# A fused attention and mixture kernel on one core: zero rows cleared by GpSimd, transposes of 112 columns, input loads asked for operand by operand

## The chip, the cores and the metric

The kernel runs on one core of a Trainium2 chip. A core has TensorE (PE; its weight loads are the separate row PEld in the profile), VectorE (DVE), ScalarE (ACT), GpSimd (POOL) and SyncE (SP), which here only issues DMAs and waits. The metric is the device time of one execution in microseconds; lower is better.

## The reference, cut to what matters

All inputs are float32. r, k, v and w have shape (4, 8, 768, 48): 4 batches, 8 heads, 768 tokens, 48 numbers per head. The first stage is a linear attention with a decaying state; the second a soft mixture of 8 experts with 4 slots each; the third a two-layer network with a squared ReLU.

```python
for t in range(S):                       # attention, for each batch and head
    cur = u * k[t] (outer) v[t]
    y[t] = r[t] @ (state + cur)
    state = w[t][:, None] * state + k[t] (outer) v[t]
x = y as (3072, 384)
logits = x @ phi; d = softmax over tokens; c = softmax over slots
slots = d.T @ x; each expert: relu(slots @ w1[e]) @ w2[e]
x = c @ slot_out
out = relu(x @ w_in) ** 2 @ w_out
```

The change touches the attention stage alone.

## The kernel before

The 32 (batch, head) pairs are worked through in `ROUNDS` = 8 rounds of four heads. A round has two pairs of heads, s = 0 and s = 1; a pair's two heads lie side by side in the partition direction, head 0 in rows 0 to 47 and head 1 in rows 64 to 111 (`TOK` = 112 rows in all, `HB` = 64). Rows 48 to 63 are padding, and rows 112 to 127 of the turned tiles belong to no head.

*Inputs.* r, k and w of a pair come into `nat[s]` (tokens in partitions, six blocks of 112 numbers for each of the three operands x: 0 is r, 1 is k, 2 is w). `load_nat` (L280) issues 12 DMAs from SP's queue for one pair: 3 operands, 2 heads, 2 halves, 72 KB each. `load_v` (L288) loads v in 2 DMAs. `nat[s]` is single: the next round's data may come only when TensorE has turned the present ones. `turn_input` (L379) transposes three blocks on TensorE (L387) into one of two PSUM banks `tbank`, and counts `t_full`; ScalarE copies them out (`input_out`, L716, the activations at L713) into `wl` (w), `rt` and `rk` (r and k, partly scaled by u), and counts `t_evac`. `T_ORDER` (L41) has 12 such turns per round: w of s = 0 and of s = 1 (two halves each), then r and k of s = 0, then r and k of s = 1. `t_use` numbers them, so a wait for `t_full` at `t_use[...] + 1` is a wait for one turn.

A transpose at L387 takes 128 columns of `nat` where a block has 112: the last 16 are the first 16 of the next block, or, after the last, a tail of `nat` that VectorE zeroes at L920. The turned bank has 128 rows; ScalarE reads the first 112.

*Levels.* A round has six levels of small matmuls on TensorE (`level`, L419, matmuls at L442, 48 each), for s = 0 and 1 in turn. Between them VectorE merges results by mask (`merge`, L979, L997), and multiplies by w (`update`, L965, L976). TensorE's order in a round is written out in L480 to L518: level 0 for both pairs; `turn_k` (transposes at L400) and `k_times_v` (L415) of the round before; level 1, level 2; turns 0 to 3 of the next round's inputs; level 3; `y_near` and `y_far` of the round before for s = 0 (L459, L475); then turns 4 to 11, two at a time between levels 3, 4 and 5; and `y_near`, `y_far` for s = 1. ScalarE also issues, from its own queue, the loads of expert weights `w1` (`load_w1`, 1.5 MB each, one in each of rounds 0 to 3, the rest in the last).

*SP's order.* In the opening both pairs' inputs, v and `phi` (L292 to L296). Then for rounds 1 and 2 `load_nat` of a pair when its last turn (k, second half) is done (L298, L303, L305). In round rd from 1 on (L307): wait for `y_mm[0]`, load v for s = 0; then for each pair wait for the last turn of round rd + 1's inputs and issue the 12 loads for round rd + 2 (L312, L313); then wait for `y_mm[1]`, load v for s = 1.

*The opening.* GpSimd writes the identity `ident` and index tiles (L356 to L363), seven operations counted by `pool_const`. VectorE runs 25 memsets (`MEMSETS`): the gaps and the tail of `nat` (L920, L923), `aa` (L925), `kv` (L926), rows 96 to 127 of `rt`, `rk0`, `rk1`, `rk2` for both pairs (L928, eight memsets of 32 partitions by 1536 elements), `w_scan` (L929) and `ybank` (L931). Then it makes masks and `comb` (L934 to L947). Each of the 39 operations counts `dve_const`; `DVE_CONSTS` is 39. TensorE waits for all 39 before the first turn (L384), and so do ScalarE before the first copy (L784) and VectorE before its first real work (L949). TensorE makes one small transpose of u earlier (L370).

Lines 547 onward are the mixture stage and the last network; nothing of them changes.

Of the kernel before, what the change touches and what calls it, by code (L numbers as in the profile page):

```python
# [13 lines left out]
def fused_kernel(nc, r, k, v, w, u, phi, w1, w2, w_in, w_out, out, debug=None):  # L14
    B, H, S, D = r.shape
    P = 128
# [21 lines left out]
    r_v, k_v, w_v = (a.rearrange("b h (g p i) d -> (b h) p g i d", p=P, i=2) for a in (r, k, w))  # L38
    v_v = v.rearrange("b h (i p) d -> (b h) p i d", p=P)
# [4 lines left out]
    t_use, t_out = {}, []  # L44
# [15 lines left out]
    with ctx:  # L60
        def sb(name, shape, dt=F32, c=ctx):
            return c.enter_context(nc.sbuf_tensor(name, shape, dt))

        def sem(name):
            return ctx.enter_context(nc.semaphore(name))
# [23 lines left out]
        ident = sb("ident", [P, P])  # L89
# [5 lines left out]
        phi_sb = sb("phi_sb", [P, KB, SL])  # L95
# [6 lines left out]

        att = ExitStack()
        sb("w1_early", [P, W1_EARLY, KB, FF], c=att)
        nat = [sb(f"nat{s}", [P, 3, PER * TOK + HB - D], c=att) for s in range(2)]
        rt = [sb(f"rt{s}", [P, 2, S], c=att) for s in range(2)]
        rk2 = [sb(f"rk2_{s}", [P, 2, S], c=att) for s in range(2)]
        rk0 = [sb(f"rk0_{s}", [P, 2, S], c=att) for s in range(2)]
# [65 lines left out]
        v_loaded = sem2("v_loaded")  # L174
        pool_const = sem("pool_const")
        dve_const = sem("dve_const")
        u_turned = sem("u_turned")
        u_copied = sem("u_copied")
        t_full = sem("t_full")
# [95 lines left out]
        @block.sync  # L275
        def _(sp):
            sp.dma_start(u_nat[:, 0:D], u).then_inc(u_loaded, 16)
            sp.dma_start(u_nat[:, HB:HB + D], u).then_inc(u_loaded, 16)

            def load_nat(rd, s):  # L280
                for x in (2, 0, 1):
                    for h in range(2):
                        dst = nat[s][:, x, 0:PER * TOK].rearrange("p (g i n) -> p g i n", i=2, n=TOK)
                        src = (r_v, k_v, w_v)[x][rd * 4 + 2 * s + h]
                        for i in range(2):
                            sp.dma_start(dst[:, :, i, HB * h:HB * h + D], src[:, :, i]).then_inc(nat_loaded[s][x], 16)

            def load_v(rd, s):  # L288
                for h in range(2):
                    sp.dma_start(v_tok[s][rd % (1 + s)][:, :, h, :], v_v[rd * 4 + 2 * s + h]).then_inc(v_loaded[s], 16)  # L290

            for s in range(2):  # L292
                load_nat(0, s)
            for s in range(2):
                load_v(0, s)
            sp.dma_start(phi_sb[:], phi.rearrange("(q p) n -> p q n", p=P)).then_inc(phi_loaded, 16)  # L296
            for s in range(2):
                sp.wait_ge(t_full, t_use[0, s, 1, 1] + 1)  # L298
                load_nat(1, s)
            load_v(1, 1)  # L300
            for rd in range(ROUNDS):
                if rd == 0:
                    sp.wait_ge(t_full, t_use[1, 0, 1, 1] + 1)  # L303
                    load_nat(2, 0)
                    sp.wait_ge(t_full, t_use[1, 1, 1, 1] + 1)  # L305
                    load_nat(2, 1)
                elif rd < ROUNDS - 1:  # L307
                    sp.wait_ge(y_mm[0], rd)
                    load_v(rd, 0)
                    if rd < ROUNDS - 2:  # L310
                        for s in range(2):
                            sp.wait_ge(t_full, t_use[rd + 1, s, 1, 1] + 1)  # L312
                            load_nat(rd + 2, s)  # L313
                    sp.wait_ge(y_mm[1], rd)
                    load_v(rd + 1, 1)
            sp.wait_ge(y_mm[0], ROUNDS - 1)
            load_v(ROUNDS - 1, 0)
            sp.wait_ge(y_mm[1], ROUNDS - 1)
            if debug is not None:
                for s in range(2):  # L320
                    sp.wait_ge(y_evac[s], 2 * ROUNDS)
                sp.dma_start(debug, X[:].rearrange("p a b c -> p (a b c)")).then_inc(stored[0], 16)
                sp.wait_ge(stored[0], 16)

            after_attention(sp)
            sp.dma_start(w2_lo[:, 3], w2_v[:, 3]).then_inc(w2_lo_loaded, 16)
            sp.wait_ge(logit_mm, 2)
            sp.dma_start(w2_lo[:, 0:3], w2_v[:, 0:3]).then_inc(w2_lo_loaded, 16)
            sp.wait_ge(slot_mm, 1)
            sp.dma_start(w_in_sb[:], w_in.rearrange("(k p) n -> p k n", p=P)).then_inc(w_in_loaded, 16)  # L330
            sp.wait_ge(up_mm, 2)
            for i in range(4):
                for e in range(NE // 2):
                    sp.dma_start(w2_hi[:, e, 2 * i:2 * i + 2], w2_v[:, NE // 2 + e, 2 * i:2 * i + 2])\
                        .then_inc(w2_hi_loaded[i], 16)
# [12 lines left out]
            with sp.Fori(0, GROUPS // 2) as gg:  # L348
                for par in range(2):
                    store(gg * 2 + par, par)  # L350
            for par in range(2):
                sp.wait_ge(stored[par], 16 * GROUPS // 2)

        @block.gpsimd
        def _(pool):
# [7 lines left out]
            pool.affine_select(out=ident[:], in_=ident[:], compare_op=ALU.not_equal, fill=1.0, base=0,  # L363
                               pattern=[[-1, P]], channel_multiplier=1).then_inc(pool_const, 1)

        @block.tensor
        def _(pe):
            pe.wait_ge(u_loaded, 32)
# [10 lines left out]
            def turn_input(rd, s, x, half):  # L379
                use = t_use[rd, s, x, half]  # L380
                bank = bank_for(use)
                pe.wait_ge(nat_loaded[s][x], 64 * (rd + 1))
                if rd == 0:
                    pe.wait_ge(dve_const, DVE_CONSTS)  # L384
                for g in range(3):
                    at = (2 * g + half) * TOK
                    last = nc.tensor.transpose(bank[:, g * P:(g + 1) * P], nat[s][:, x, at:at + P], ident[:])  # L387
                last.then_inc(t_full, 1)

            def turn_inputs(rd, first, count):  # L390
# [13 lines left out]
            def k_times_v(rd, s):  # L404
                pe.wait_ge(t_evac, t_out[t_use["k", rd, s, 1]])
                pe.wait_ge(v_loaded[s], 32 * (rd + 1))
                if s == 0 and rd > 0:
                    pe.wait_ge(y_evac[1], 2 * rd)
                if s == 1:
                    pe.wait_ge(kv_evac[0], 2 * (rd + 1))  # L410
                for c in range(NC - 1):
                    i, par = divmod(c, 2)
                    rows = slice(C * par, C * par + C)
                    for h, (a, b) in enumerate(HEADS):
                        last = nc.tensor.matmul(ybank[a:b, 512 * par + i * D:512 * par + (i + 1) * D],  # L415
                                                k_tok[s][rows, i, a:b], v_tok[s][rd % (1 + s)][rows, i, h, :], start=True, stop=True)
                last.then_inc(kv_mm[s], 1)
# [292 lines left out]
        def _(act):  # L710
# [70 lines left out]
                src = src.rearrange("p q s -> p (q s)").unsqueeze(1).to_broadcast([HB, B, 4])  # L781
                nc.scalar.activation(u_col[a:b].rearrange("p (n f) -> p n f", f=4), src, ACT.Copy).then_inc(u_copied, 1)
            act.wait_ge(u_copied, 2)
            act.wait_ge(dve_const, DVE_CONSTS)  # L784
            inputs_out(0, 0, 12)
            for rd in range(ROUNDS):
                ahead = rd < ROUNDS - 1
# [129 lines left out]
        @block.vector  # L917
        def _(dve):
            for s in range(2):
                nc.vector.memset(nat[s][:, :, PER * TOK:], 0.0).then_inc(dve_const, 1)  # L920
                for x in range(3):
                    gaps = nat[s][:, x, 0:PER * TOK].rearrange("p (n t) -> p n t", t=TOK)[:, :, D:HB]
                    nc.vector.memset(gaps, 0.0).then_inc(dve_const, 1)  # L923
                for b in range(2):
                    nc.vector.memset(aa[b][s][:], 0.0).then_inc(dve_const, 1)  # L925
                nc.vector.memset(kv[s][:], 0.0).then_inc(dve_const, 1)  # L926
                for tile in (rt[s], rk0[s], rk1[s], rk2[s]):
                    nc.vector.memset(tile[96:P], 0.0).then_inc(dve_const, 1)  # L928
                nc.vector.memset(w_scan[s][:, :, 0], 0.0).then_inc(dve_const, 1)  # L929
            dve.wait_ge(u_copied, 2)  # L930
            nc.vector.memset(ybank[:], 0.0).then_inc(dve_const, 1)  # L931
# [221 lines left out]


POOL_CONSTS = 7
MEMSETS = 25
DVE_CONSTS = MEMSETS + 14


# [21 lines left out]
```

## Time and profile before

| what | us |
|---|---|
| median of 3 runs | 602.36 |
| the three runs | 591.55, 602.36, 605.16 |
| the profiled execution's own time | 597.78 |
| its span in the profile | 596.0 |
| granted clock of TensorE, mean | 0.892 |

The profile is of one execution. Its span (first to last instruction) is 1.8 us less than the time of that execution. The start times of rows count from the span's start. Attention takes the span up to about 305 us, the mixture up to about 365 us, the last network the rest. A granted clock of 1.00 is 2.4 GHz and 0.50 is 1.2 GHz.

### The profile page before, as it was taken

The numbers are of one execution on the slowest core, as the hardware profiler recorded it, in microseconds if no ns is written. First come the engines' busy times: TensorE is split into PE (matmuls) and PEld (weight loads), VectorE is DVE, ScalarE is ACT, GpSimd is POOL, SyncE is SP. The second block draws the span as 40 slices with busy tenths as digits, with TensorE's granted clock in tenths as the row PEclk, the third lists the DMA queues.
The fourth block names the chain that finished last, engine by engine and source line by source line (L and its number), as shares of the span: only waits on it lengthen the run. The fifth ranks groups of instructions, "written<-read, shape, count | busy, mean of one in ns | idle before, by whom it ended". The sixth has DMA issues, their size and how long they took to land.

```text
span 596.0 us, 20917 instructions
## 1 busy us (share of the span) xinstructions
PE 509.0 (85%) x9002; PEld 454.0 (76%) x9002; DVE 345.2 (58%) x593; ACT 283.9 (48%) x593; POOL 1.2 (0%) x11
## 2 busy tenths in 40 slices
PE   0377688988898896868887886999999999999996
PEld 0266677977787785767763345999999999999996
DVE  7687666677666675874425315755555555555553
ACT  1245353454435262622431315766666565656653
POOL 0000000000000000000000000000000000000000
PEclk9997968598958667995798997999999999999999
DMA  6268535565616144136339993010101010101011
GB/s 114 48 133 190 156 69 99 156 116 141 117 37 109 37 84 82 24 111 253 108 108 338 393 329 106 1 41 2 40 1 41 1 41 0 40 0 40 3 39 40
DMA packets 119796, 56.37 MB, mean 95 GB/s; under 512 B 102944, under 2 KB 116256, under 8 KB 119328
## 3 DMA queue, kind: packets, MB, share of 16 engines
q1 hardware_dynamic: 116512, 42.54, 28.6%
q10 hardware_dynamic: 3200, 12.58, 5.8%
q8 instruction: 69, 1.13, 0.8%
q14 instruction: 15, 0.12, 0.1%
HBM read 50.38 MB, written 4.72 MB: 92 GB/s over the span
## 4 chain that ended last, share of the span: by engine, by line
PE 51%; DVE 3%; issue 2%; ACT 1%; ACTq 0%; DVEq 0%
PE bank L677 11%; PE bank L678 11%; PE bank L679 11%; PE bank L667 4%; PE bank L616 2%; PE bank L593 2%; PE ybank L459 2%; PE lbank L442 2%; PE ybank L475 1%; PE bank L529 1%; PE bank L575 1%; DVE rk L976 1%; PE bank L553 1%; PE tbank L400 1%; PE bank L571 0%
## 5 line engine op out<-in xcount | busy, mean ns | idle before, releaser
L677 PE MATMUL bank<-wo_high,h_high 128*128 128x384 f32 x384 | 130.0, 338 | 2.1 <-DVE h_low L1141 1.9
L678 PE MATMUL bank<-wo_low,h_high 128*128 128x384 f32 x384 | 129.4, 337 | 0.0
L679 PE MATMUL bank<-wo_high,h_low 128*128 128x384 f32 x384 | 129.3, 337 | 0.0
L442 PE MATMUL lbank<-rk 64*64 64x32 f32 (+1 forms) x3840 | 89.8, 242 | 27.2 <-issue 22.5
L442 PEld LDWEIGHTS lbank<-rk 64*64 64x64 f32 (+1 forms) x3840 | 79.3, 160 | 41.5 <-issue 35.9
L1139 DVE CAST h_high<-h_sq 128x384 fp32r<-128x384 f32 x128 | 46.0, 359 | 97.7 <-PE bank L679 88.9
L997 DVE COPY_PREDICATED aa<-masks,lbank 128x384 f32<-128x384 int32 (+1 forms) x80 | 59.2, 749 | 73.6 <-PE lbank L442 73.3
L886 ACT ACTIVATE h_relu<-bank 128x384 f32<-128x384 f32 x128 | 62.9, 492 | 75.4 <-PE bank L667 75.1
L387 PE MATMUL tbank<-ident,nat 128*128 128x128 f32 x288 | 60.4, 363 | 25.1 <-DVE comb L947 20.4
L976 DVE TENSOR_TENSOR rk<-rk,wl 112x768 f32<-112x768 f32 x80 | 76.0, 956 | 2.5 <-PE lbank L442 2.5
L677 PEld LDWEIGHTS bank<-wo_high,h_high 128*128 128x128 f32 x384 | 72.9, 190 | 3.3 <-issue 2.9
L1141 DVE TENSOR_TENSOR h_low<-h_sq,h_high 128x384 fp32r<-128x384 f32 x128 | 71.5, 559 | 4.4
L678 PEld LDWEIGHTS bank<-wo_low,h_high 128*128 128x128 f32 x384 | 73.0, 190 | 0.0
L679 PEld LDWEIGHTS bank<-wo_high,h_low 128*128 128x128 f32 x384 | 72.9, 190 | 0.0
L890 ACT ACTIVATE h_sq<-h_relu 128x384 f32<-128x384 f32 x128 | 67.4, 527 | 4.1
L387 PEld LDWEIGHTS tbank<-ident,nat 128*128 128x128 f32 x288 | 43.8, 185 | 30.9 <-issue 23.0
L667 PE MATMUL bank<-c_st,m_st 128*128 (+1 forms) x126 | 42.4, 337 | 0.4 <-ACT h_relu L886 0.4
L713 ACT ACTIVATE wl<-tbank 112x384 f32<-112x384 f32 x32 | 16.3, 530 | 50.3 <-PE tbank L387 49.4
L775 ACT ACTIVATE xs<-ybank 128x288 f32<-128x288 f32 x32 | 11.4, 408 | 53.0 <-PE ybank L475 53.0
L459 PE MATMUL ybank<-v_tok,aa 64*64 64x48 f32 x768 | 31.7, 245 | 0.0
L459 PEld LDWEIGHTS ybank<-v_tok,aa 64*64 64x64 f32 x768 | 30.0, 162 | 0.7 <-issue 0.3
L713 ACT ACTIVATE rt<-tbank,u_col 112x384 f32<-112x384 f32 x32 | 19.6, 612 | 13.4 <-PE tbank L387 12.8
(120 smaller groups left out, 450.8 us busy)
## 6 DMA issues: line engine op xcount, KB each, us to landing
w_sb<-in_moe_w_dram ACTq DMA_DIRECT2D x8, 1536.0 KB, 7.7
w_hi<-in_moe_w_dram SPq DMA_DIRECT2D x16, 384.0 KB, 9.0
nat<-in_w_dram SPq DMA_DIRECT2D x64, 72.0 KB, 2.4
nat<-in_r_dram SPq DMA_DIRECT2D x64, 72.0 KB, 2.4
nat<-in_k_dram SPq DMA_DIRECT2D x64, 72.0 KB, 2.4
v_tok<-in_v_dram SPq DMA_DIRECT2D x32, 144.0 KB, 3.0
w_lo<-in_moe_w_dram SPq DMA_DIRECT2D x1, 4608.0 KB, 16.3
out_dram<-o_sb SPq DMA_DIRECT2D x8, 576.0 KB, 3.0
```

The costliest lines, as they stand in the source:

```text
L387: last = nc.tensor.transpose(bank[:, g * P:(g + 1) * P], nat[s][:, x, at:at + P], ident[:])
L442: last = nc.tensor.matmul(dst, src[a:b, 1, t0:t0 + rows], mov, start=True, stop=True)
L459: last = nc.tensor.matmul(ybank[rows, at:at + D], aa[rd % 2][s][rows, PER * h + i, :], v_tok[s][rd % (1 + s)][rows, i, h, :], start=(i == ...
L667: nc.tensor.matmul(h_bank[fb % 2][:, 0:GT * P], m_st[:, fb * P:(fb + 1) * P], c_st[:, bass.ds(g * (GT * P), GT * P)], start=True, stop=Tru ...
L677: nc.tensor.matmul(acc, hi, wo_high[:, fb, :], start=(fb == 0), stop=False)
L678: nc.tensor.matmul(acc, hi, wo_low[:, fb, :], start=False, stop=False)
L679: last = nc.tensor.matmul(acc, lo, wo_high[:, fb, :], start=False, stop=(fb == NF - 1))
L886: nc.scalar.activation(h_relu[fb % 2][:], h_bank[fb % 2][:, 0:GT * P], ACT.Relu).then_inc(relu_done, 1)
L890: nc.scalar.activation(h_sq[fb % 2][:], h_relu[fb % 2][:], ACT.Square).then_inc(sq_done, 1)
L976: nc.vector.tensor_tensor(scaled_half(rk[rd % 3][s], m), scaled_half(rk[rd % 3][s] if lv else rt[s], m), by, ALU.mult).then_inc(updated[s], 1)
L997: nc.vector.copy_predicated(dst, mask, data).then_inc(merged[s], 1)
L1141: nc.vector.tensor_tensor(h_low[i][:], h_sq[i][:], h_high[i][:].bitcast(F32), ALU.subtract)\
```

## The change

1. In the opening GpSimd, after its seven constants, clears rows 96 to 127 of the eight tiles `rt`, `rk0`, `rk1`, `rk2`, each memset waiting for the one before; VectorE no longer does. ScalarE waits for these eight (`rows_zero`) and no longer for `dve_const` before its first copy.
2. TensorE's first turns wait for the six memsets of gaps in `nat` (`pad_done`), which VectorE now runs first. The wait for `dve_const` is in the first `k_times_v`. VectorE's own wait stays. `MEMSETS` is 9, `DVE_CONSTS` 23.
3. The transposes at L387 take 112 columns and write 112 rows; the tail of `nat` and its memsets go.
4. SP asks for each operand separately: the loads of operand x wait for the last turn of that x, not of the whole pair. They are still issued as one run of 12 per pair, in the order w, r, k, and the place of the run among the loads of v is the same. In the opening the inputs come in the order w of s = 0, w of s = 1, r and k of s = 0, r and k of s = 1. A last wait for `y_mm[1]` goes.

```diff
-        nat = [sb(f"nat{s}", [P, 3, PER * TOK + HB - D], c=att) for s in range(2)]
+        nat = [sb(f"nat{s}", [P, 3, PER * TOK], c=att) for s in range(2)]
...
+            for s, x in ((0, 2), (1, 2), (0, 0), (0, 1), (1, 0), (1, 1)):
+                for h in range(2):
+                    load_nat(0, s, x, h)
...
+            def next_nat(rd, s, x, h):
+                if rd < ROUNDS:
+                    if h == 0:
+                        sp.wait_ge(t_full, t_use[rd - 1, s, x, 1] + 1)
+                    load_nat(rd, s, x, h)
+
+            def whole_nat(rd, s):
                 for x in (2, 0, 1):
                     for h in range(2):
+                        next_nat(rd, s, x, h)
...
             for s in range(2):
-                sp.wait_ge(t_full, t_use[0, s, 1, 1] + 1)
-                load_nat(1, s)
-            load_v(1, 1)
+                whole_nat(1, s)
+            for h in range(2):
+                load_v(1, 1, h)
             for rd in range(ROUNDS):
-                if rd == 0:
-                    sp.wait_ge(t_full, t_use[1, 0, 1, 1] + 1)
-                    load_nat(2, 0)
-                    sp.wait_ge(t_full, t_use[1, 1, 1, 1] + 1)
-                    load_nat(2, 1)
-                elif rd < ROUNDS - 1:
+                if rd > 0:
                     sp.wait_ge(y_mm[0], rd)
-                    load_v(rd, 0)
-                    if rd < ROUNDS - 2:
-                        for s in range(2):
-                            sp.wait_ge(t_full, t_use[rd + 1, s, 1, 1] + 1)
-                            load_nat(rd + 2, s)
+                    for h in range(2):
+                        load_v(rd, 0, h)
+                for s in range(2):
+                    whole_nat(rd + 2, s)
+                if rd > 0 and rd < ROUNDS - 1:
                     sp.wait_ge(y_mm[1], rd)
-                    load_v(rd + 1, 1)
-            sp.wait_ge(y_mm[0], ROUNDS - 1)
-            load_v(ROUNDS - 1, 0)
-            sp.wait_ge(y_mm[1], ROUNDS - 1)
+                    for h in range(2):
+                        load_v(rd + 1, 1, h)
...
+            pool.wait_ge(pool_const, POOL_CONSTS)
+            for n, tile in enumerate(rt + rk0 + rk1 + rk2):
+                if n:
+                    pool.wait_ge(rows_zero, n)
+                pool.memset(tile[96:P], 0.0).then_inc(rows_zero, 1)
...
                 if rd == 0:
-                    pe.wait_ge(dve_const, DVE_CONSTS)
+                    pe.wait_ge(pad_done, 6)
                 for g in range(3):
                     at = (2 * g + half) * TOK
-                    last = nc.tensor.transpose(bank[:, g * P:(g + 1) * P], nat[s][:, x, at:at + P], ident[:])
+                    last = nc.tensor.transpose(bank[0:TOK, g * P:(g + 1) * P], nat[s][:, x, at:at + TOK], ident[:])
...
+                if rd == 0:
+                    pe.wait_ge(dve_const, DVE_CONSTS)
...
-            act.wait_ge(dve_const, DVE_CONSTS)
+            act.wait_ge(rows_zero, 8)
...
             for s in range(2):
-                nc.vector.memset(nat[s][:, :, PER * TOK:], 0.0).then_inc(dve_const, 1)
-                for x in range(3):
-                    gaps = nat[s][:, x, 0:PER * TOK].rearrange("p (n t) -> p n t", t=TOK)[:, :, D:HB]
-                    nc.vector.memset(gaps, 0.0).then_inc(dve_const, 1)
+                for x in (2, 0, 1):
+                    gaps = nat[s][:, x].rearrange("p (n t) -> p n t", t=TOK)[:, :, D:HB]
+                    nc.vector.memset(gaps, 0.0).then_inc(pad_done, 1)
+            for s in range(2):
...
-                for tile in (rt[s], rk0[s], rk1[s], rk2[s]):
-                    nc.vector.memset(tile[96:P], 0.0).then_inc(dve_const, 1)
...
-MEMSETS = 25
+MEMSETS = 9
```

## Rows read from the trace of the kernel before

**Rows 1.** The page: busy time, granted clock and DMA share in 40 slices.

```profile
PE 509.0 (85%) x9002; PEld 454.0 (76%) x9002; DVE 345.2 (58%) x593; ACT 283.9 (48%) x593; POOL 1.2 (0%) x11
...
PEclk9997968598958667995798997999999999999999
DMA  6268535565616144136339993010101010101011
```

**Rows 2.** Timeline of the opening: start us, us, engine, line, operation, [idle before].

```profile
0.75 0.20 POOL L356 MEMSET ident<- 128x128 f32 x1 [0.29 <-POOLq L1170]
...
1.41 0.10 POOL L361 MEMSET u_nat<- 8x16 f32 x1
1.48 0.28 POOL L363 TENSOR_SCALAR_AFFINE_SELECT ident<-ident 128x128 f32<-128x128 f32 x1
...
5.46 1.34 DVE L928 MEMSET rk<- 32x1536 f32 x1 [0.27 <-issue]
...
22.78 0.36 DVE L947 TENSOR_REDUCE comb<-ident 128x32 f32<-128x128 f32 x1
...
23.29 4.25 PE L387 MATMUL tbank<-ident,nat 128*128 128x128 f32 x18 [20.41 <-DVE comb L947]
24.29 1.07 ACT L713 ACTIVATE wl<-tbank 112x384 f32<-112x384 f32 x2 [20.99 <-PE tbank L387]
```

**Rows 3.** Timeline of the opening, SP's queue: first and last load of inputs.

```profile
1.56 1.99 SPq L286 DMA_DIRECT2D nat<-in_w_dram  x4
...
12.09 2.08 SPq L286 DMA_DIRECT2D nat<-in_k_dram  x4
```

**Rows 4.** The tile nat: time from issue to landing.

```profile
DMA to landing us min/median/max: 1.8/2.4/6.9
```

**Rows 5.** Timeline: the first level of round 0.

```profile
32.01 0.93 PE L442 MATMUL lbank<-rt 64*64 64x64 f32 x48
```

**Rows 6.** Stretches, one a round: rounds 0, 3, 5, 7 (busy, clock, DMA share, GB/s).

```profile
32.00:53.90 21.90, 16.45 (x617) 13.95 (x616) 18.75 (x27) 10.47 (x23) 0.00 (x0) 0.93 0.79 181
...
123.00:153.50 30.50, 25.55 (x914) 22.48 (x907) 22.33 (x30) 14.92 (x34) 0.00 (x0) 0.89 0.57 128
...
187.40:222.20 34.80, 30.44 (x919) 27.23 (x912) 22.31 (x30) 15.14 (x34) 0.00 (x0) 0.71 0.38 70
...
254.30:286.60 32.30, 24.55 (x881) 22.61 (x872) 18.19 (x23) 7.46 (x18) 0.00 (x0) 0.68 0.49 168
```

**Rows 7.** Who waited for whom, PE, 24 to 290 us: total, times, longest.

```profile
PE lbank L442 <- issue: 23.5, 19, 3.1
```

**Rows 8.** Timeline: three of these waits, in rounds 1, 5 and 7.

```profile
76.14 0.85 PE L442 MATMUL lbank<-rk 64*64 64x32 f32 x21 [3.05 <-issue]
...
196.06 0.59 PE L442 MATMUL lbank<-rk 64*64 64x32 f32 x26 [2.36 <-issue]
...
263.30 0.90 PE L442 MATMUL lbank<-rk 64*64 64x32 f32 x49 [1.59 <-issue]
```

**Rows 9.** DMA queues, 24 to 290 us: the queue of instructions (packets, MB, share).

```profile
q8 instruction: 55, 0.90, 1.4%
```

**Rows 10.** Timeline: a w1 load; first nat and last v load issued around round 4's end.

```profile
68.70 0.37 ACTq L232 DMA_DIRECT2D w_sb<-in_moe_w_dram  x1
...
179.20 1.97 SPq L286 DMA_DIRECT2D nat<-in_w_dram  x4
...
193.91 1.61 SPq L290 DMA_DIRECT2D v_tok<-in_v_dram  x2
```

**Rows 11.** Timeline: six transposes of inputs and six of k, at clock 1.00, then 0.50.

```profile
38.85 0.88 PE L387 MATMUL tbank<-ident,nat 128*128 128x128 f32 x6
...
124.61 0.79 PE L400 MATMUL tbank<-ident,rk 112*128 112x112 f32 x6
...
166.38 1.54 PE L387 MATMUL tbank<-ident,nat 128*128 128x128 f32 x6
...
286.60 1.38 PE L400 MATMUL tbank<-ident,rk 112*128 112x112 f32 x6
```

More of the change, by code:

```diff
@@ L176, in fused_kernel @@
         dve_const = sem("dve_const")
+        pad_done = sem("pad_done")
+        rows_zero = sem("rows_zero")
         u_turned = sem("u_turned")
@@ L278, in _, with load_nat, load_v @@
             sp.dma_start(u_nat[:, HB:HB + D], u).then_inc(u_loaded, 16)
-            def load_nat(rd, s):
+            def load_nat(rd, s, x, h):
+                dst = nat[s][:, x].rearrange("p (g i n) -> p g i n", i=2, n=TOK)
+                src = (r_v, k_v, w_v)[x][rd * 4 + 2 * s + h]
+                for i in range(2):
+                    sp.dma_start(dst[:, :, i, HB * h:HB * h + D], src[:, :, i]).then_inc(nat_loaded[s][x], 16)
+            def load_v(rd, s, h):
+                sp.dma_start(v_tok[s][rd % (1 + s)][:, :, h, :], v_v[rd * 4 + 2 * s + h]).then_inc(v_loaded[s], 16)
@@ new lines, in _ @@
+            for s, x in ((0, 2), (1, 2), (0, 0), (0, 1), (1, 0), (1, 1)):
[3 more added lines that the diff above has]
+                for h in range(2):
+                    load_v(0, s, h)
+            sp.dma_start(phi_sb[:], phi.rearrange("(q p) n -> p q n", p=P)).then_inc(phi_loaded, 16)
+            def next_nat(rd, s, x, h):
[3 more added lines that the diff above has]
+                    load_nat(rd, s, x, h)
@@ L281, in load_nat @@
+            def whole_nat(rd, s):
                 for x in (2, 0, 1):
                     for h in range(2):
[L283 to L290, printed above, removed]
@@ L292, in _ @@
-            for s in range(2):
-                load_nat(0, s)
-            for s in range(2):
-                load_v(0, s)
-            sp.dma_start(phi_sb[:], phi.rearrange("(q p) n -> p q n", p=P)).then_inc(phi_loaded, 16)
-            for s in range(2):
-                sp.wait_ge(t_full, t_use[0, s, 1, 1] + 1)
-                load_nat(1, s)
-            load_v(1, 1)
-            for rd in range(ROUNDS):
-                if rd == 0:
-                    sp.wait_ge(t_full, t_use[1, 0, 1, 1] + 1)
-                    load_nat(2, 0)
-                    sp.wait_ge(t_full, t_use[1, 1, 1, 1] + 1)
-                    load_nat(2, 1)
-                elif rd < ROUNDS - 1:
-                    sp.wait_ge(y_mm[0], rd)
-                    load_v(rd, 0)
-                    if rd < ROUNDS - 2:
-                        for s in range(2):
-                            sp.wait_ge(t_full, t_use[rd + 1, s, 1, 1] + 1)
-                            load_nat(rd + 2, s)
+                        next_nat(rd, s, x, h)
@@ L316, in _ @@
-            sp.wait_ge(y_mm[0], ROUNDS - 1)
-            load_v(ROUNDS - 1, 0)
-            sp.wait_ge(y_mm[1], ROUNDS - 1)
+                    for h in range(2):
+                        load_v(rd + 1, 1, h)
             if debug is not None:
@@ L919, in _ @@
             for s in range(2):
-                nc.vector.memset(nat[s][:, :, PER * TOK:], 0.0).then_inc(dve_const, 1)
-                for x in range(3):
-                    gaps = nat[s][:, x, 0:PER * TOK].rearrange("p (n t) -> p n t", t=TOK)[:, :, D:HB]
-                    nc.vector.memset(gaps, 0.0).then_inc(dve_const, 1)
+                for x in (2, 0, 1):
+                    gaps = nat[s][:, x].rearrange("p (n t) -> p n t", t=TOK)[:, :, D:HB]
+                    nc.vector.memset(gaps, 0.0).then_inc(pad_done, 1)
+            for s in range(2):
                 for b in range(2):
```

## The prediction

> **What bounds the kernel now.** I read the page first. TensorE is busy 509.0 of 596.0 us, the next engine, VectorE, 345.2, and GpSimd 1.2 [rows 1]. The last network and the mixture are untouched, so I looked only at the first 305 us. The slices of granted clock there show TensorE falling toward half speed in the middle of almost every round, while after slice 25 the clock stays near full.
>
> Then the timeline of the opening. TensorE does nothing useful until 23.29, idle for 20.41 us, and what ends the wait is `comb`, VectorE's last constant, at 22.78 for 0.36 us. The inputs are not what it waits for: SP issues the last of them from 12.09 to 14.17 [rows 3], and one lands 2.4 us after its issue in the median [rows 4], so all are there at about 16.6. VectorE's chain of constants bounds the opening. Eight of its pieces are memsets of 32x1536 that take 1.34 us and 0.27 of issue between them, 1.61 each, 12.9 us in all [rows 2]. ScalarE's first copy is at 24.29 [rows 2], the first level at 32.01 [rows 5], so from the first copy to the first level it is 7.72 us.
>
> Then one stretch per round. A round lasts 30.5 to 34.8 us. Round 5, with the clock at 0.71, is the longest of those shown at 34.80, round 3 at 0.89 takes 30.50 with as much work, and TensorE's busy time goes from 25.55 to 30.44 between them [rows 6]. So a round is bound by TensorE where the clock is low.
>
> Last, the waits. TensorE's largest is for nothing that the profile names ("issue"), 23.5 us in 19 pieces before L442 alone, the longest 3.1 [rows 7]. One of 3.05 ends at 76.14, after a 1.5 MB load was issued at 68.70 [rows 8, 10]. The queue of instructions moved 55 packets of 0.90 MB in these 266 us, some 16 KB each [rows 9], which is about the size of TensorE's instruction stream. I read these waits as instructions that come late, behind data in the same 16 DMA engines when there is data (196.06, wait 2.36, while the run of loads that began at 179.20 ended only with v at 193.91), but not only then: round 7 loads no inputs and has one of 1.59 [rows 8, 10].
>
> **The change part by part.**
>
> *GpSimd's eight memsets.* No row shows GpSimd clearing 1536 elements. A memset of 16 elements takes it 0.10 and one of 128 elements 0.20 [rows 2], so 112 elements cost 0.10, 0.89 ns each, and 1536 would take 1.46 us. Lower end: VectorE's 1.34 with no gap. Upper end: twelve times the whole 0.20, 2.4, with 0.3 for each wait, 2.7. I take 1.46 and VectorE's gap of 0.27 for the wait between them, 1.73, as the rows of the engine itself are the nearest. Eight are 13.8 us. They start when GpSimd's last constant is done, 1.48 + 0.28 = 1.76, so `rows_zero` is full at about 15.6 (12.5 by the lower end, 23.4 by the upper).
>
> *TensorE's and ScalarE's earlier start.* VectorE's six gap memsets are done in the first 2 us. TensorE turns the first two banks when w of s = 0 has landed: the first issue run ends at 3.55, and 2.4 more is about 6. Then it waits for ScalarE. ScalarE's first copy is at 15.6, against 24.29: 8.7 us earlier. From there the chain to the first level is the same 7.72 us, at 23.3. It is not held by loads: the last operand is there at 16.6, and its turns come in the last quarter of this chain. VectorE's constants, with 12.9 us of memsets gone, end at about 10.3, before ScalarE's second copy, so VectorE's own wait costs nothing; if that cover went, `w_pairs` would be late by as much. v, in the same queue as before, is wanted only in round 1. Gain of the opening: 8.7 us; ends 11.8 and 0.9. Nothing is queued behind GpSimd's new waits, as it does nothing else in the kernel. Behind ScalarE's wait stand its copies, and behind these TensorE's third turn.
>
> *112 columns.* The moving operand is `ident`, still 128 columns; only the stationary side and the rows written get narrower. Six transposes of inputs take 0.88 at full clock and 1.54 at half. Six of k, with 128 stationary columns but 112 moving ones, take 0.79 and 1.38 [rows 11]. That is 15 and 27 ns less each, close to what two passes of 16 moving columns take at 2.4 and 1.2 GHz. So the moving side explains what the rows show, and the narrower stationary side I cost at nothing. Ends: 0, and what the k rows save, 288 x 0.015 to 0.027, 4.3 to 7.8 us, of which only the part with TensorE on the path counts, say 4. Against a loss nothing is added: same count of instructions.
>
> *SP's waits.* The 144 KB of each operand is asked for as soon as that operand is turned. In a round the run of 12 began at 179.20, after k of s = 0 was turned, and went on until v at 193.91 [rows 10]. In the changed kernel w can be issued right behind v of s = 0, some 5 us earlier, and the run ends about 5 us earlier, near the round's end at 187.4. SP's waits are three per pair and not one, but the same queue of 12 and 2 follows, and nobody waits for the inputs before the next round's level 2, so the transfers themselves are hidden either way. What they can change is the instructions that come late: fewer at the start of a round, more where a w1 load runs. Ends: the 23.5 us of such waits fall to one of 1.59 in each of eight rounds, a gain of 10.8; or the loads meet the w1 loads, a loss of 11 (worked out below). I take a gain of 0.5, nearest to the fact that round 7, without such loads, is at 32.30 no quicker than the others [rows 6].
>
> The Trainium skill, "Runtime: NRT & Kernel Launch", section on instruction fetch mechanics, says that an engine's sequencer fetches its own instructions in blocks of 16 KB and that crossing a block's boundary is mostly hidden. By that rule SP's part would be worth nothing and the sum 0.5 us higher. The packets agree with the block's size; the 23.5 us of waits [rows 7] speak against their being hidden here.
>
> *Sum.* 8.7 + 0.5 + 0 = 9.2 us off. The profiled execution took 597.78 (span 596.0 and 1.8 around it), so 588.6 by it. It lies 4.6 below the median of the runs, 602.36, by which it would be 593.2. The runs spread over 13.6 us, so I cannot say which is the kernel's usual time, and take the middle: 591.
>
> **The rivals.**
>
> *GpSimd is slow.* A memset takes 2.4 to 2.7 us, alone or because VectorE's memsets and GpSimd's hold each other up. `rows_zero` is full at 20 or later. For it: no row of that size. Against it: 0.10 for 112 elements. Opening gain 1 to 4, time 597.
>
> *The clock falls in the opening.* TensorE would work at 6 us, stop until 15, and go on at half speed. For it: rounds show the clock low after waits of 2 to 3 us that follow busy stretches [rows 1, 8]. Against it: before 23.29 TensorE had been idle for 20 us after one transpose, and slices 1 and 2 stand at 9 [rows 1]. At half speed the 16.45 us of busy TensorE in round 0, at 0.93 [rows 6], would take up to 30, of which gaps hide some 5; if it lasts for half the round, 4 us are lost. Time 595. The Trainium skill, "TensorE: Matmul & The Clock Gate", section on the HAM clock gate, says that idleness halves the clock and activity restores it. By that rule this rival is what happens. The rows of rounds agree, the opening before does not.
>
> *Instructions come in time.* The loads leave the start of rounds, the late instructions shrink there, and with them the falls of the clock. Rounds 1, 2, 4 and 5 come near round 3's 30.50, some 3 to 4 us each for two or three of them. Against it: round 7. Time 581.
>
> *Loads meet loads (the other side).* The w1 loads of rounds 0 to 3 are issued when the inputs are now asked for, or shortly before (68.70, the second of them). The wait for instructions grows there, and the clock falls in the rounds that had kept it: round 3 goes from 30.50 to round 5's 34.80, by 4.3; I allow 3 for one more round and 4 for round 0, whose clock was 0.93, 11 in all [rows 6]. It decides only if all of these fall: 597.8 - 8.7 + 11 = 600.1, 604.7 by the median.
>
> **How the numbers follow.** Forecast 0.50, slow GpSimd 0.13, the clock in the opening 0.12, instructions in time 0.15, loads meeting loads 0.10. The predicted time is 591, the forecast's. The range reaches up over slow GpSimd and the opening's clock to 601 and down to 581, that is, into the third rival; it holds also the 13.6 us between runs, of which a median of three keeps about half. A difference of over 2%, 12 us, is about what a measurement of this kernel can tell from no change. Below 590.3 lie all of the third rival and a good third of the forecast's chance, given the spread of the runs: faster 0.36. Over 614 lies only a part of the fourth with bad luck in the runs: slower 0.05. The same: 0.59.
>
> **What the profile afterwards would show.** Eight POOL memsets of 32x1536 from 1.8, about 1.73 apart, the last done at 15 to 16. The first L387 at about 6, ScalarE's first copy at 15.6, the first level at 23.3. PEclk at 9 in the first three slices. Six transposes of inputs still at 0.88 and 1.54. In a middle round the first `nat` load a few us after `y_far` of s = 0 and the last before or at the round's end. The "issue" waits of L442 near 23 us, rounds of 30 to 35 us, and the mixture's start some 9 us earlier than 305. Wrong would be: memsets over 2.4 us apart; a low clock between 15 and 45 us; transposes shortened by 15 ns or more; or a sum of rounds 1 to 7 that moves by more than 5 us, which would say that SP's part outweighs the opening.

## The result, and the profile afterwards

The changed kernel takes 588.05 us in the median of 10 runs (582.84 to 592.82), the kernel before 602.23 (591.55 to 608.29, 10 runs). The ratio is 0.9844, 95% interval 0.9777 to 0.991: faster by 9.4 us, surely by 5, and not surely by 2%. The medians lie 14.2 us apart; a ratio here compares only the quicker executions of the two kernels, so it is not the quotient of the medians. Two more executions of the changed kernel, the profiled one and one of 575.55 us, are not among the ten. The forecast was 591.

The profiled execution took 586.83 us, the one of the kernel before 597.78. Its page, in the parts that answer to [rows 1]:

```profile
span 585.0 us, 20916 instructions
...
PE 509.3 (87%) x9002; PEld 452.7 (77%) x9002; DVE 334.0 (57%) x583; ACT 283.2 (48%) x593; POOL 12.2 (2%) x19
...
PEclk9958579698889985865998998999999999999999
DMA  6884453638445351172259973010101010101001
```

TensorE's work is the same, VectorE has 11.2 us less, GpSimd 11.0 more, and the span is 11.0 us shorter. The timeline of the opening, to be held against [rows 2] and [rows 5]:

```profile
1.81 2.80 POOL L376 MEMSET rt<- 32x1536 f32 x2
...
4.67 8.52 POOL L376 MEMSET rk<- 32x1536 f32 x6
...
5.35 1.50 PE L399 MATMUL tbank<-ident,nat 128*112 128x128 f32 x6 [2.55 <-issue]
...
13.29 0.90 ACT L727 ACTIVATE wl<-tbank 112x384 f32<-112x384 f32 x2 [10.07 <-POOL rk L376]
...
13.85 3.02 PE L399 MATMUL tbank<-ident,nat 128*112 128x128 f32 x12 [7.00 <-ACT wl L727]
...
22.27 2.64 PE L456 MATMUL lbank<-rt 64*64 64x64 f32 x96
```

Six memsets take 8.52 us, 1.42 each. ScalarE's first copy waits for the last of them, at 13.29 instead of 24.29. The first level is at 22.27 instead of 32.01, 9.74 us earlier. From the first copy to the first level it is now 8.98 us and was 7.72: TensorE's transposes follow each other at 0.25 us here. The tile `nat` in two stretches of the kernel before, 23.2 to 26.3 and 28 to 32, and in the changed one from 13.8 to 22.2 (duration in ns, min/median/max), shows why:

```profile
L387 PE MATMUL tbank<-ident,nat x12: 421/421/476, 23.3 to 26.0; 128*128 128x128 f32 x12
...
L387 PE MATMUL tbank<-ident,nat x18: 272/273/330, 28.2 to 31.8; 128*128 128x128 f32 x18
```

```profile
L399 PE MATMUL tbank<-ident,nat x30: 421/421/463, 13.8 to 21.9; 128*112 128x128 f32 x30
```

421 ns is what such a transpose takes where the clock is recorded at 0.50 and 273 where it is at 1.00. The kernel before left the low clock at 26.8 us, in the middle of its chain, where its record of the clock has its first entry. The changed one has the low clock through the whole chain, and its record begins at 24.6. Before the first entry both pages show the clock as full. Three stretches of the changed kernel show what followed in round 0:

```profile
24.60:27.90 3.30, 2.11 (x116) 1.76 (x108) 3.17 (x4) 0.00 (x0) 0.00 (x0) 1.00 0.65 108
28.00:45.00 17.00, 16.71 (x367) 14.64 (x368) 12.45 (x21) 6.47 (x14) 0.00 (x0) 0.50 0.82 198
45.10:46.30 1.20, 1.20 (x58) 0.98 (x56) 1.20 (x3) 1.15 (x3) 0.00 (x0) 1.00 0.78 136
```

The clock rose at 24.6, fell again at 28.0, during a wait of 1.13 us for VectorE, and came back at 45.0.

The stretches, one a round, of the changed kernel, rounds 0, 3, 5, 6 and 7, and the sum of all eight, against [rows 6]:

```profile
22.30:46.30 24.00, 22.43 (x617) 19.78 (x616) 18.20 (x27) 9.78 (x20) 0.00 (x0) 0.64 0.80 177
...
118.60:148.00 29.40, 24.90 (x913) 21.37 (x907) 22.16 (x30) 14.66 (x34) 0.00 (x0) 0.94 0.58 131
...
178.20:206.90 28.70, 22.72 (x915) 19.83 (x910) 22.19 (x30) 14.55 (x34) 0.00 (x0) 1.00 0.45 83
206.90:243.50 36.60, 31.81 (x917) 28.34 (x912) 22.52 (x31) 15.19 (x34) 0.00 (x0) 0.67 0.23 43
243.50:276.60 33.10, 25.16 (x877) 23.18 (x869) 18.16 (x22) 7.48 (x18) 0.00 (x0) 0.65 0.48 164
sum 254.30, PE 211.83 PEld 187.56 DVE 172.29 ACT 107.41 POOL 0.00; mean PE 26.48 PEld 23.45 DVE 21.54 ACT 13.43 POOL 0.00
```

Of these, round 5 lasts 28.70 us at full clock and round 6 36.60 at 0.67, with nearly the same work. The eight together take 254.3 us and took 254.6 before (32.0 to 286.6). But they are not alike one by one: rounds 0 and 1 take 24.0 and 38.3 us and took 21.9 and 35.2, and the later ones make up for it. So in these two executions nearly all of the gain up to the end of attention is the 9.74 us of the opening, and the mixture's logits begin at 299.14 instead of 308.69. The last 1.4 us of the 11.0 come in the later stages, where nothing was changed.

The waits for "issue", TensorE, 16 to 280 us, against [rows 7]:

```profile
PE lbank L456 <- issue: 22.9, 15, 3.7
PE ybank L429 <- issue: 5.2, 3, 2.0
```

They are as large as before (23.5 at the level matmuls). The two traces bear out the prediction's reading of these waits. Each of the 14 unnamed waits over 1 us in the rounds of the kernel before, and of the 15 in the changed one, ended 1.2 to 1.7 us after a 16 KB packet of the instruction queue had landed, while such packets come 4.7 us apart. They also stand where the clock falls: all nine falls in the rounds of the kernel before, and six of seven in the changed one, came during such a wait or at most 2.5 us after it; the seventh is the one at 28.0. That the waits bring the falls about is likely by this, but no run here tested it.

### The profile page after: what moved, and what is told of

Read it like the earlier page. It is cut to its first block, busy times and chain, and to the rows that moved or that the text cites. A ratio compares the mean times of both kernels' runs of the same rounds, so it can differ in the third digit from the quotient of the medians.

```text
span 585.0 us, 20916 instructions
## 1 busy us (share of the span) xinstructions
PE 509.3 (87%) x9002; PEld 452.7 (77%) x9002; DVE 334.0 (57%) x583; ACT 283.2 (48%) x593; POOL 12.2 (2%) x19
## 3 DMA queue, kind: packets, MB, share of 16 engines
q8 instruction: 69, 1.13, 0.8%
## 4 chain that ended last, share of the span: by engine, by line
PE 58%; issue 3%; DVE 2%; ACT 2%; ACTq 0%; DVEq 0%
PE bank L691 12%; PE bank L692 11%; PE bank L693 11%; PE lbank L456 4%; PE bank L681 4%; PE ybank L473 2%; PE bank L630 2%; PE bank L607 2%; PE ybank L489 2%; PE tbank L399 1%; PE bank L543 1%; PE tbank L412 1%; PE ybank L429 1%; PE bank L589 1%; PE bank L567 1%
## 5 line engine op out<-in xcount | busy, mean ns | idle before, releaser
L456 PEld LDWEIGHTS lbank<-rk 64*64 64x64 f32 (+1 forms) x3840 | 80.9, 163 | 36.9 <-issue 31.9
L399 PE MATMUL tbank<-ident,nat 128*112 128x128 f32 x288 | 61.0, 366 | 13.9 <-ACT wl L727 7.0
L399 PEld LDWEIGHTS tbank<-ident,nat 128*112 128x112 f32 x288 | 42.8, 176 | 21.0 <-ACT wl L727 7.9
L789 ACT ACTIVATE xs<-ybank 128x288 f32<-128x288 f32 x32 | 11.4, 408 | 54.0 <-PE ybank L489 54.0
```

Source lines behind the costliest of these rows:

```text
L399: last = nc.tensor.transpose(bank[0:TOK, g * P:(g + 1) * P], nat[s][:, x, at:at + TOK], ident[:])
L456: last = nc.tensor.matmul(dst, src[a:b, 1, t0:t0 + rows], mov, start=True, stop=True)
```

## The experiments

Theory A: the gain is the opening's, from ScalarE's earlier first copy. Theory B: a good part comes from SP's separate waits or from the narrower transposes. Each recorded expectation below has an A and a B of its own. Each kernel is compared with the kernel before on the same chip.

**1. The opening alone** (the kernel before with parts 1 and 2 of the change and the new order of the first loads, which was not run by itself; the tail of `nat` counts `pad_done` too):

```diff
-                    pe.wait_ge(dve_const, DVE_CONSTS)
+                    pe.wait_ge(pad_done, 8)
...
-            act.wait_ge(dve_const, DVE_CONSTS)
+            act.wait_ge(rows_zero, 8)
```

> The kernel before with the opening's part of the change alone: GpSimd clears the rows, the waits at the opening are split, the first loads come in the new order; transposes stay at 128 columns and SP's later loads wait for the whole pair. Theory A (the gain is the opening's): first level at 22.3 us as in the changed kernel, total 9 us under the kernel before, ratio about 0.985. Theory B (SP's separate waits or the narrower transposes carry a good part): first level at 22.3 too, but the total only some 4 us under, ratio about 0.993.

Measured: first level at 22.36, median 586.85 against 601.46, ratio 0.976 (0.9702 to 0.9817). That is 11 to 18 us, against B as expected there, and in its middle more than the first comparison gave for the whole change. On the same chip the whole change gave 0.9701 (experiment 4), some 3.5 us more than this, though the intervals overlap. The 11 to 18 us are also more than the 9.7 us by which the first level comes earlier. What makes up the rest stays open: in its profile the rounds from first level to the last `turn_k` take 254.1 us, as in both others.

**2. SP's waits alone:**

```diff
-                sp.wait_ge(t_full, t_use[0, s, 1, 1] + 1)
-                load_nat(1, s)
+                whole_nat(1, s)          # waits for each operand's own last turn
```

> The kernel before with SP's separate waits for the later loads alone (opening, transposes and the order of the first loads as before). Theory A: the loads start some 5 us earlier in each round, first level at 32.0, total within 2 us of the kernel before. Theory B: 4 us or more under it, because instructions for TensorE come late less often at the start of rounds (the issue waits before the level matmuls fall from 23.5 to under 18 us). Theory C (loads meet the expert weights): 4 us or more over it.

Measured: 593.62 against 601.46, ratio 0.9926 (0.9869 to 0.9983), a gain of 1 to 8 us. In its profile the first level came 1.3 us later, at 33.32, as the low clock lasted through its opening (transposes of 421 ns up to 33.0, the first entry of the clock at 36.5). So SP's part is worth something, and more likely 4 us than 0.5; the difference between experiments 4 and 1 is of that size too. The waits that B named do not prove its reason: they are 18.0 us before the level matmuls here, but 18.1 in the first experiment, which has the old waits, and 22.9 in the changed kernel, which has the new ones. They differ that much between executions.

**3. Narrow transposes alone:**

```diff
-                    last = nc.tensor.transpose(bank[:, g * P:(g + 1) * P], nat[s][:, x, at:at + P], ident[:])
+                    last = nc.tensor.transpose(bank[0:TOK, g * P:(g + 1) * P], nat[s][:, x, at:at + TOK], ident[:])
```

> The kernel before with the input transposes narrowed to 112 stationary columns alone (the zeroed tail stays, unused). Theory A (the moving side sets the pace): six transposes take 0.88 and 1.54 us as before, total the same within 1 us. Theory B (the weight load is in the path): 0.80 and 1.46, total 3 to 4 us less.

Measured: 598.65 against 601.46, ratio 0.998 (0.9889 to 1.0072). The tile `nat` in this kernel, over the whole span:

```profile
L387 PEld LDWEIGHTS tbank<-ident,nat x288: 130/166/217, 23.3 to 252.8; 128*112 128x112 f32 x144
L387 PE MATMUL tbank<-ident,nat x288: 272/417/462, 23.3 to 252.9; 128*112 128x128 f32 x144
```

The weight load is shorter (130 at least, 137 before), the matmul is not: 272 and 417 ns, 269 and 417 before. The load is hidden behind it. The interval of the total does not exclude B's 3 to 4 us of gain; the rows do not show any. Its round 0 took 23.9 us at a clock of 0.64, behind the old opening: the changed opening is not needed for a low clock in round 0.

**4. The changed kernel once more.**

> The changed kernel once more, with a profile of another execution. If the difference of the rounds between the two kernels is chance of the single execution, its round lengths differ from the first profile's by 2 to 4 us in single rounds, with falls of the clock in other places, while the first level stays at 22.3. If the change itself sets them, the rounds agree within 0.5 us. Total about 588.

Measured: 584.0 against 601.46, ratio 0.9701 (0.9641 to 0.9761). First level at 22.30. Rounds of 24.1, 38.1, 34.5, 29.9, 30.8, 32.1, 36.8 and 31.5 us: round 5 is 3.4 longer than in the first profile, round 7 is 1.6 shorter, and one wait of 2.93 us stands at 38.2, where there was none. Rounds 0 to 3 and 6 agree within 0.5 us. So some single rounds are a matter of the execution, and rounds 0 and 1 of this kernel came out long in both profiles. The interval does not touch that of the first comparison (0.9777 to 0.991), although the kernel is the same: sessions on different chips differ by more than such an interval says.

**5. ScalarE waits for four memsets:**

```diff
-            act.wait_ge(rows_zero, 8)
+            act.wait_ge(rows_zero, 4)        # and for 8 before round 1's copies
```

> The changed kernel, but ScalarE's first copies wait for four of GpSimd's memsets (rt and rk0, all that round 0 writes), and for all eight only before round 1's copies. The four are done at 1.8 + 4 x 1.42 = 7.5 us. Theory A (GpSimd's chain bounds the changed opening, the loads come next): first copy at 7.6, the last operand lands at about 16.6, first level at about 18.2 instead of 22.3, 4 us less than the changed kernel. Theory B (the loads already bound it): first level stays at 22.

Measured: first copy at 7.56, first level at 17.53, 4.7 us earlier than in the changed kernel, but 585.96 us, ratio 0.9761 (0.9699 to 0.9823), no better than it. TensorE's waits, 17 to 46 us, name the first place where the gain goes:

```profile
PE tbank L399 <- DMA nat<-in_w_dram: 3.5, 1, 3.5
```

Round 0 now lasts 26.2 us. In it w of s = 1 for round 1 is issued at 24.3, behind r and k of s = 0, and lands after its turn is due. That is the run per pair of heads, which the change kept. The clock is at 0.50 from 29.3 to 43.0, too, and experiment 12 separates the two.

**6. TensorE kept busy in the opening:**

```diff
             turn_inputs(0, 0, 2)
+            for n in range(32):
+                nc.tensor.transpose(lbank[0][:, P * (n % 4):P * (n % 4) + P], ident[:], ident[:])
             turn_inputs(0, 2, 10)
```

> The changed kernel, with 32 transposes of the identity into an unused PSUM bank between TensorE's second and third input turn, so that it does not stand idle from 6.9 to 13.9 us. Theory A (the opening runs at half speed because TensorE works in pieces there, though the record of the clock says 1.00): six transposes take 0.9 and not 1.5 us after the first copy, the first level is at 21.0 instead of 22.3 and the 96 matmuls of level 0 take 1.7 and not 2.6 us; total 2 to 4 us less. Theory B (the speed has another cause, such as cold weights or ScalarE's copies): nothing moves, or the extra transposes delay the third turn.

Measured: 585.31, ratio 0.9785 (0.9723 to 0.9846). The timeline of TensorE:

```profile
6.77 4.53 PE L496 MATMUL lbank<-ident 128*128 128x128 f32 x32
13.87 0.94 PE L399 MATMUL tbank<-ident,nat 128*112 128x128 f32 x6 [2.56 <-ACT wl L730]
...
16.66 2.38 PE L399 MATMUL tbank<-ident,nat 128*112 128x128 f32 x9 [0.35 <-ACT rk L730]
```

The first eight extra transposes still take 421 ns each. Then the clock rises, at 8.6 us, where its record begins, and the others take 273 ns; the next six after the pause are quick too, 0.94 against 1.50. At 15.4 the clock falls: nine take 2.38 us. The first level comes at 21.62, half of the 1.3 us expected. So the slow transposes come from the low clock, as A says. The cure holds only for 1.5 us, and the total does not show it.

**7. Four memsets and two queues** (as 5; the twelve first loads of s = 1 issued from ScalarE's queue):

> As the one with four waits, and the first twelve loads of s = 1 are issued from ScalarE's queue beside SP's. Theory A (the issue time of 24 loads on one queue bounds the loads): the last operand lands by 11 us and the first level is at about 16.6, 5 to 6 us less than the changed kernel. Theory B (the two queues share what makes the descriptors, or the DMA engines are full): landing at 15 or later, first level at 18 or later, no gain over the kernel with four waits.

Measured: 584.71, ratio 0.9762 (0.972 to 0.9804), first level at 17.89. The timeline shows both queues issuing at once:

```profile
5.01 2.13 ACTq L796 DMA_DIRECT2D nat<-in_k_dram  x4
...
5.71 2.08 SPq L286 DMA_DIRECT2D nat<-in_k_dram  x4
```

All inputs are asked for by 7.8 us, not 14.2, so the queues don't hold each other up in issuing. The transfers do slow: k lands 3.1 us (from SP) and 3.8 us (from ScalarE) after its issue in the median, where 2.4 was usual, still by about 11 us. But ScalarE can start only at 8.87, after its own issuing and its table load, and from there the low clock's 9.0 us follow. Theory B's result, for another reason than B's.

**8. VectorE clears the rows**, right behind the gaps, with the same split waits:

> The changed kernel, but VectorE clears the eight tiles itself, right behind the gaps, with the same split waits; GpSimd does nothing more. Theory A (the move to GpSimd matters because VectorE's own constants follow): first copy at 14.5 us (1.5 + 8 x 1.61), first level at about 23.5, VectorE's constants end only at 23 and level 1 comes 2 to 3 us later than in the changed kernel; total 2 to 3 us more. Theory B (splitting the waits was enough, who clears does not matter): total the same within 1 us.

Measured: 593.72 in only 4 runs (582.41 to 600.62), ratio 0.9794 (0.9688 to 0.99). First copy at 14.57, first level at 23.55, VectorE's constants end at 22.84 and its first real work is at 22.87, and level 1 begins at 28.27 against 25.36, all where A had it. The total does not settle it: by the medians it lies 6 to 10 us over the changed kernel's, by the ratios between that kernel's two (0.9844 and 0.9701). So that the opening needed GpSimd, and not only the split waits, is shown for 1.3 us at the first level and 2.9 at level 1, and not for the total.

**9. The kernel before once more.**

> The kernel before, once more, against itself. The ratio is 1 within its interval, which tells what the other ratios are worth. Theory A (the first profile of it was of a quick execution): its round 0 lasts about 24 us as in four other kernels and not 21.9, and the attention ends 2 to 4 us later than in the first profile. Theory B (round 0 is really quicker here): 21.9 again.

Measured: ratio 1.0034 (0.9983 to 1.0085). Round 0 lasts 23.1 us, attention ends at 284.29, earlier than in the first profile and not later. So the first profile was not one with short rounds; A fails. Round 0 is shorter in both profiles of this kernel (21.9 and 23.1) than in the changed kernel's two (24.0 and 24.1), and so is round 1 (35.2 and 35.1 against 38.3 and 38.1). Experiments 2 and 3, with the old opening, had 24.3 and 23.9 in round 0, 37.4 and 36.1 in round 1, so what lengthens these rounds stays open.

**10. The rows cleared twice:**

```diff
-            for n, tile in enumerate(rt + rk0 + rk1 + rk2):
+            for n, tile in enumerate((rt + rk0 + rk1 + rk2) * 2):
...
-            act.wait_ge(rows_zero, 8)
+            act.wait_ge(rows_zero, 16)
```

> The changed kernel, but GpSimd clears its eight tiles twice, and ScalarE waits for all sixteen: the first copy comes at 1.8 + 16 x 1.42 = 24.6 us, as late as in the kernel before, with everything else of the change in place. Theory A (all of the gain is the earlier first copy): total within 2 us of the kernel before, ratio about 1. Theory B (some 5 us of it come from the rest, above all SP's order of loads): 5 us under it, ratio about 0.992.

The timeline:

```profile
16.11 8.52 POOL L376 MEMSET rk<- 32x1536 f32 x6
24.72 0.90 ACT L727 ACTIVATE wl<-tbank 112x384 f32<-112x384 f32 x2 [21.50 <-POOL rk L376]
...
33.72 1.56 PE L456 MATMUL lbank<-rt 64*64 64x64 f32 x48
```

Measured: 596.97 against 600.5, ratio 0.9973 (0.9933 to 1.0014). With the first copy 11.4 us later than in the changed kernel, 9 to 13 us of the total come back (medians of 588.05 and 584.0 there). This is the plainest proof of A. What is left, 1.6 us (0.8 over to 4 under; 3.5 by the medians), is what the rest of the change gives. The first level came 1.6 us later than in experiment 9, so that the rest may be worth some 3 us, which agrees with experiment 2.

**11. No input loads after round 1** (r, k and w of rounds 2 to 7 are left out, and these rounds compute on round 1's):

```diff
-                if rd < ROUNDS:
+                if rd < 2:
...
-                pe.wait_ge(nat_loaded[s][x], 64 * (rd + 1))
+                pe.wait_ge(nat_loaded[s][x], 64 * min(rd + 1, 2))
```

> The changed kernel without the input loads of rounds 2 to 7 (r, k and w; it computes these rounds on round 1's inputs); v, phi and the weights are still loaded. Theory A (TensorE's instructions come late by themselves wherever it is quick, the input loads matter little): the issue waits stay above 20 us and the total falls by under 4 us. Theory B (the input loads hold the instructions up): the waits fall to under 12 us, the clock falls less often, and the total is 10 us or more under the changed kernel's.

Measured: 574.25, ratio 0.9543 (0.9473 to 0.9613), 10 to 14 us under the changed kernel. Its waits, TensorE, 15 to 290 us:

```profile
PE lbank L456 <- issue: 20.8, 16, 3.3
PE ybank L429 <- issue: 5.8, 4, 2.0
```

The total is theory B's, the waits are theory A's. The input loads cost these microseconds, but not, as far as one profile shows (of an execution of 582.9 us), through late instructions: these go on without the loads, and the waits over 1 us still end 1.3 to 1.5 us after a packet of instructions. Its eight rounds take 248.3 us against 254.3. By which way the loads cost them stays open.

**12. Four memsets, later inputs in the order of their turns:**

```diff
-                for s in range(2):
-                    whole_nat(rd + 2, s)
+                for s, x in ((0, 2), (1, 2), (0, 0), (0, 1), (1, 0), (1, 1)):
+                    for h in range(2):
+                        next_nat(rd + 2, s, x, h)
```

> The kernel with four waits, whose first level came 4.7 us earlier but whose round 0 then waited 3.5 us for w of s = 1. Here all later inputs are asked for in the order in which they are turned (w of both pairs first). Theory A (that wait ate the gain): no wait for nat in round 0, round 1 starts at about 41.5 instead of 43.7, total 3 to 5 us under the changed kernel, ratio about 0.970. Theory B (the gain is lost in the clock anyway): the wait is gone but the total is the same within 2 us.

Measured: 584.06 in 6 runs (574.92 to 587.68) against 600.5, without an interval. The wait of 3.5 us is gone; one for r stands in its place:

```profile
39.01 1.50 PE L404 MATMUL tbank<-ident,nat 128*112 128x128 f32 x6 [1.38 <-DMA nat<-in_r_dram]
```

Round 0 still lasts 25.8 us and round 1 starts at 43.49, with transposes of 1.53 from 24.71 on. Theory B by its own mark: the wait is gone, the total the same within 2 us as the lower of the changed kernel's medians. No version here beats the changed kernel by more than its sessions differ.

## Why the prediction was right, and where not

*The opening.* Right in its mechanism, and near in its sum. GpSimd's memsets were put at 1.73 us each and took 1.42: 1.37 for the memset where 1.46 was taken, and 0.05 for the wait between two, where VectorE's gap of 0.27 was taken. So the first copy came at 13.29 and not 15.6. The step "From there the chain to the first level is the same 7.72 us" failed: it took 8.98, and in `rows_twice` 9.00. The two errors partly cancel, 9.74 us against the 8.7 forecast. Experiment 10 shows that the earlier copy carries the gain.

*The clock.* I gave the rival of the low clock 0.12 and held against it that slices 1 and 2 stand at 9. That reading was the failed step. The record shows 1.00 until its first entry, while transposes take 421 ns. By durations the low clock is there in both kernels; in the changed one it lasted through the whole chain, and that costs 1.3 us before the first level. So the rival's condition came true: TensorE went on at half speed at 13.85, not after a fall, as the rival had it, but before the clock had risen at all. A fall came as well, at 28.0, and the low clock then held to 45.0. With that, the prediction's own sign of being wrong, a low clock between 15 and 45 us, appeared. Round 0 had TensorE busy for 22.43 us against 16.45 and was 2.1 us longer, so together 3.4 us in the profiles, near the rival's 4; but experiment 3 had such a round 0 behind the old opening, and in the sum of the eight rounds nothing is lost. The Trainium skill, "TensorE: Matmul & The Clock Gate", section on the HAM clock gate, takes the low clock as the state after idleness; by that rule the rival happens, and the durations of these rows agree.

*112 columns.* Right at nothing by the rows (the matmul's 272 and 417 ns stay); the interval of experiment 3 is too wide to say so of the total.

*SP's waits.* The loads start where the prediction had them: after v of s = 0, at 168.05 in round 4, 20.1 us into the round where it was 25.7, and the run ends with v at 182.97, after the round's end at 178.2 by 5 us, not at it. The term was mis-sized: "I take a gain of 0.5" stands against 4.5 us (1 to 8) in experiment 2, and 1.6 (from 0.8 over to 4 under) in experiment 10. The argument for it, that round 7 without such loads is no quicker, was too weak: without the loads the kernel is 10 to 14 us quicker (experiment 11).

*The rivals.* GpSimd was not slow. "Loads meet loads" did not show in the sum of the rounds, which stayed at 254; rounds 0 and 1 did get longer, by 4 to 5 us together, and the cause of that is open. "Instructions come in time" did not happen, the waits are as large as before. That these waits are instructions that come late was right: the times of the packets in the instruction queue show it.

*The number.* 591 was the middle between two ways to take the start; by the runs' median it would have been 593.2. The measured 588.05 is 5 below that, of which 1 is the opening and 4 of the size that SP's part was short by in experiment 2. That 591 came within 3 us is in part luck, of the lower start and of the errors in the opening that cancel; two sessions of the same kernel differ by 4 us. The range held.

## What to carry to other kernels

Split a wait for "all constants" into what each consumer touches first, and give the longest chain to an idle engine: that moved the first level by 9.7 us. Most of that is open to any engine that is free early: VectorE itself, with the waits split, reached the first level only 1.3 us later (experiment 8). The next 4.7 us, taken the same way, brought nothing, since the next wait (a load behind two others in one queue) and a low clock stood right behind; so look for what is late next before paying for the edit. Where one kernel's runs spread over 15 us, compare executions by many runs, and take from a profile only stretches that repeat, such as the opening here.

## What the runs showed of the hardware

- The record of the granted clock showed 1.00 before its first entry while TensorE ran at half speed: 421 ns a transpose against 273 right behind the entry (at 26.8 us in the kernel before, at 8.6 in experiment 6).
- Unnamed waits of TensorE over 1 us, 14 and 15 in the two kernels' rounds, each ended 1.2 to 1.7 us after a 16 KB packet of instructions, and 15 of 16 falls of the clock came during such a wait or at most 2.5 us after it.
- GpSimd clears 32 partitions by 1536 elements in 1.37 us, VectorE in 1.34; with the wait or gap to the next one it is 1.42 and 1.61.
- SP's and ScalarE's queues issued loads at the same time, about 0.52 us each, without slowing each other's issuing; k's landing went from 2.4 us to 3.1 and 3.8.
- The same kernel gave ratios of 0.9844 (0.9777 to 0.991) and 0.9701 (0.9641 to 0.9761) in two sessions.
